# The hand-over from attention to the MLP: block 0 before the last eviction, the second matrix loaded earlier and split over 13 steps

## The chip, the core and the metric

The kernel runs on one core of a Trainium2 chip. The time is device microseconds (us) of that core for one execution; lower is better. The engines are named as the profile names them: PE (TensorE, matrix products; PEld its weight loads), DVE (VectorE), ACT (ScalarE), POOL (GpSimd) and SP (SyncE, which here only issues DMAs). Each engine runs its own program in order and waits for the others through semaphores.

## The reference

Attention with a hashed mask on 2 batches, 8 heads, 768 positions, head size 64; an MLP with a rational function on the 1536 tokens; and a gated mixture of 8 experts (one per token). The change lies where the first ends and the second begins.

```python
# attention: mask = q_bucket == k_bucket; attn = softmax(where(mask, q k^T / 8, -1e9))
x = attn_out.transpose(0, 2, 1, 3).reshape(B * S, H * D)       # 1536 x 512
h = x @ w_in                                                   # 1536 x 2048
P = a[0] + a[1] * h + a[2] * h**2 + a[3] * h**3
Q = 1.0 + abs(b[0]) * abs(h) + abs(b[1]) * h**2
g = P / (Q + 1e-06)
x2 = g @ w_out                                                 # 1536 x 512
# x2 then goes through the experts
```

## The kernel before

**Split products.** Products that need full precision are made of rounded parts: each operand is split into a rounded part (hi) and a remainder (lo), and hi x hi, hi x lo and lo x hi are summed. So x, `w_in`, g and `w_out` (the second matrix) all exist as hi and lo; ACT makes most hi parts by a copy, DVE or POOL the lo parts by a subtraction.

**Attention** takes 16 heads as 8 pairs (`PAIRS`), `par` 0 and 1 in a pair. For each head PE makes scores, transposes the probabilities and multiplies with v into `ps_o`. Then the head's x goes through a chain of engines: ACT evicts it into `x_raw` (`evict_x`, L804), POOL scales it by the rows' inverse sums (`scale_x`, L1374, which waits for a DMA of the inverses, `scale_in`), ACT rounds it into `x_st` (`x_hi`, L809), POOL makes the remainder (`lo_of_x`, L1383), and SP places both by two DMAs in `xT` (`place_x`, L300).

**The MLP** takes the tokens in 4 groups of 3 tiles and, in a group, 16 blocks of 128 hidden columns (`NF`), here called block 0 to 15. A block on PE is an up product (`mlp_up`, L577, 12 products into a bank `h_bank`) and a down product (`mlp_down`, L587, 9 products into three accumulators, one of which is `ps_o`). Between them, for block f: ACT computes the square, the absolute value and a scaled copy (`from_hidden`, L851), DVE builds Q and P (`from_hidden`, L1106: L1110, L1113, L1115), ACT a logarithm and an exponential (`first_inverse`, L859: 1/Q), DVE refines and divides (`divide`, L1118: L1123, L1125, L1129), ACT rounds g (`hi_of_g`, L872), POOL makes its remainder (`lo_of_g`, L1456). PE's step f makes the up product of block f + 3 and then the down product of block f (`mlp_step`, L645). ACT's step f does in this order: rounding of g of block f - 2, 1/Q of block f - 1, the three functions of block f. DVE's step f: division of block f - 1, Q and P of block f.

**The second matrix in the first group.** `w_out` comes in 16 pieces (256 KB each) through three buffers `x2_sb`: SP loads piece f (`load_wout`, L367), ACT rounds it (`hi_of_wout`, L867), DVE makes the remainder (`lo_of_wout`, L1132), and then the buffer is free for piece f + 3. In the first `TAIL` steps of the first group, which are written out ahead of the loop, ACT and DVE take pieces 16 f // TAIL to 16 (f + 1) // TAIL - 1 at the end of their step f (L907, L1158). From step `TAIL` on, PE, ACT and DVE are in a loop over the groups (L674, L914, L1165).

**The order around the change.** PE (L660 to L671): the end of attention's pair, up of block 0, the last attention product (`step(PAIRS, 2)`), up of 1 and 2, a wait for the eviction of `ps_o` (`x_raw_made`), then the steps. ACT (L846 to L913): rounding of x of head 14, eviction of head 15, the steps; the rounding of x of head 15 comes in step 1, and a wait for all placings (`x_out`) in step 4, since the later pieces of `wout_hi` lie over the buffers of x. DVE waits for the last attention product (L1103) before its first step. POOL: the scaling of head 15, `lo_of_g` of block 0, the remainder of x of head 15, `lo_of_g` of 1, 2, and so on. SP (L379 to L391): pieces 0 to 2, the inverses, the placing of heads 14 and 15 (each after its remainder), then pieces 3 to 15, each when its buffer is free. PE waits for the placings behind step `TAIL` (L672).

Of the kernel before, what the change touches and what calls it, by code (L numbers as in the profile page):

```python
# [26 lines left out]
def fused_kernel(nc, q, k, v, proj, w_in, w_out, mlp_a, mlp_b, w_gate, w_ogate, w1, w2, out):  # L27
# [8 lines left out]
    HEADS = NB * NH  # L36
    PAIRS = HEADS // 2
# [4 lines left out]
    GT = TH  # L42
# [18 lines left out]
    with ExitStack() as ctx:  # L61
# [184 lines left out]
        x2_rows = x2_dram.rearrange("(b p j) d -> b j p d", b=NB, p=P)  # L246
        W2C = NE // CD
        PIECES = NF
        TAIL = 10
        SPARE = 4096  # L250

        block = ctx.enter_context(nc.Block())
# [3 lines left out]
        START = 1  # L256
# [6 lines left out]
        def at(i, c):  # L263

            return (i if 0 <= c < STEPS else i + c // STEPS), c % STEPS

        def there(i, c):

            return not isinstance(i, int) or 0 <= STEPS * i + c < STEPS * PAIRS
# [3 lines left out]
        def _(sp):  # L273
# [26 lines left out]
            def place_x(i, par):  # L300
                blocks = xT[par * D:(par + 1) * D, :, :, :, :].bitcast(F32).rearrange(
                    "p c (q b g) l n -> p (c q) g b (l n)", q=NB, b=BLOCKS)
                where = bass.ds((i & (CD - 1)) * NB + ((i >> 2) & (NB - 1)), 1)
                for g in range(2):
                    sp.dma_start(blocks[:, where, g, :, :], x_st[par][g * D:(g + 1) * D, :, :, :].bitcast(F32).rearrange(
                        "p (o b) l n -> p o b (l n)", o=1)).then_inc(x_out[par], 16)
# [5 lines left out]
            def load_scale(par):  # L312
                for g in range(2):
                    sp.dma_start(scale_row[g * D:(g + 1) * D, 0:S - 1],
                                 inv_dram[par:par + 1, g:g + S - 1].to_broadcast([D, S - 1])).then_inc(scale_in, 16)
# [51 lines left out]
            def load_wout(f):  # L367
                sp.dma_start(x2_sb[f % GT][:], wout_rows[f]).then_inc(wout_in[f % GT], 16)
# [14 lines left out]
            sp.wait_ge(inv_out, 16 * HEADS)  # L383
            sp.wait_ge(x_scaled, HEADS - 1)
            load_scale(1)
            for par in range(2):
                sp.wait_ge(x_lo_made, START + HEADS - 1 + par)
                place_x(PAIRS - 1, par)
            for f in range(GT, NF):
                sp.wait_ge(wout_lo_made, f - GT + 1)  # L390
                load_wout(f)  # L391

            def store_x2(g):
                for m in range(GT):
                    if m == 1:
                        hold(sp, x2_dve, g + 1)
                    else:
                        hold(sp, x2_act, 2 * g + 1 + m // 2)
                    sp.dma_start(x2_rows[(g >> 1) & (NB - 1), (g & 1) * GT + m], x2_sb[m][:]).then_inc(x2_out[m], 16)
# [48 lines left out]
        def _(pe):  # L448
# [196 lines left out]
            def mlp_step(g, f, first=False, last=False):  # L645

                if f + 3 < NF:
                    mlp_up(g, f + 3)
                elif f < NF - 1 and not last:
                    mlp_up(g + 1, f + 3 - NF)  # L650
                mlp_down(g, f, first)
                if f == NF - 1 and not last:
                    mlp_up(g + 1, 2)
                if not first and f in (1, 3, 5):
                    turn_x2(g - 1, f // 2)
                if not first and f in (2, 4, 6):
                    tile_logits(g - 1, f // 2 - 1)
# [11 lines left out]
            pe.wait_ge(x_raw_made, START + HEADS)  # L669
            for f in range(TAIL):  # L670
                mlp_step(0, f, first=True)  # L671
            for par in range(2):  # L672
                pe.wait_ge(x_out[par], 16 * START + 32 * PAIRS)
            with pe.Fori(0, GROUPS - 1) as g:  # L674
                for f in range(TAIL, TAIL + NF):
                    mlp_step(g + f // NF, f % NF)
            for f in range(TAIL, NF - 2):
                mlp_step(GROUPS - 1, f, last=True)
# [99 lines left out]
        def _(act):  # L778
# [6 lines left out]
            def copy_qk(i, par, hb, first=False, bank=ps_p):  # L785
                act.wait_ge(qk_turned, 4 * i + 2 * par + hb + 1)
                if hb == 0 and not first:
                    act.wait_ge(qk_parts, 4 * i + 2 * par)
                    act.wait_ge(hashed, 2 * i + par)
                act.activation(qkT[:, hb * HALF:(hb + 1) * HALF], bank[:, 0:HALF], ACT.Copy).then_inc(qk_copied, 1)  # L790

            def exp_scores(i, c):

                act.wait_ge(biased, STEPS * i + c + 1)
                act.activation(probs[c % 2][:].rearrange("p (b n) -> p b n", b=2), ps_s[c % 2][:, :, 0:HALF], ACT.Exp,  # L795
                               bias=exp_bias[:, c:c + 1], scale=exp_scale[:, c:c + 1],
                               accum_out=row_sum[:, c:c + 1]).then_inc(exped, 1)

            def copy_probs(i, c):
                act.wait_ge(p_turned, 2 * (STEPS * i + c) + 2)  # L800
                act.activation(probsT[c % 4][:, TH:QT, :].rearrange("p t n -> p (t n)"), ps_t[1][:, 0:HALF],  # L801
                               ACT.Copy).then_inc(pT_hi_half, 1)

            def evict_x(i, par):  # L804
                act.wait_ge(attended, BLOCKS * (2 * i + par + 1))
                act.wait_ge(x_lo_made, START + 2 * i + par - 1)
                act.activation(x_raw[par][:], ps_o[:, 0:HALF], ACT.Copy).then_inc(x_raw_made, 1)

            def x_hi(i, par):  # L809
                act.wait_ge(x_scaled, 2 * i + par + 1)  # L810
                act.wait_ge(x_out[par], 16 * START + 32 * i)
                act.activation(x_st[par][:, :, 0, :], x_raw[par][:].rearrange("p (b n) -> p b n", b=BLOCKS), ACT.Copy).then_inc(x_hi_made, 1)

            def step(i, c):
                par, cc = c // QT, c % QT
                if there(i, c):
                    exp_scores(i, c)
                if cc in (2, 4) and there(i + 1, 0):
                    copy_qk(i + 1, par, cc // 2 - 1)
                if there(i, c - 1):  # L820
                    copy_probs(*at(i, c - 1))
                if cc == 2 and there(i, c - QT):
                    evict_x(*((i, 0) if par else (i - 1, 1)))
                if cc == 3 and there(i, c - 2 * QT) and there(i, c):
                    x_hi(i - 1, par)
# [19 lines left out]
                step(PAIRS - 1, c)  # L845
            step(PAIRS, 0)  # L846
            x_hi(PAIRS - 1, 0)
            step(PAIRS, 2)


            def from_hidden(g, f):  # L851
# [15 lines left out]
            def hi_of_wout(f):  # L867

                act.wait_ge(wout_in[f % GT], 16 * (f // GT + 1))
                act.activation(wout_hi[:, f, :], x2_sb[f % GT][:], ACT.Copy).then_inc(wout_hi_made, 1)  # L870

            def hi_of_g(g, f):  # L872
                n = NF * g + f
                act.wait_ge(g_made, n + 1)
                act.activation(g_hi[f % 4][:], num_b[f % 4][:], ACT.Copy).then_inc(g_hi_made, 1)  # L875

            def copy_outputs(g, m):

                if m == 0:
                    act.wait_ge(acc_made, (GT - 1) * g + 1)  # L880
                else:
                    act.wait_ge(down_made, NF * (g + 1))
                act.wait_ge(x2_out[m], 16 * START + 16 * g)
                act.activation(x2_sb[m][:], acc_bank[m][:], ACT.Copy).then_inc(x2_act, 1)
# [7 lines left out]
            def mlp_step(g, f, first=False):  # L892
                if not (first and f < 2):
                    hi_of_g(*((g, f - 2) if f >= 2 else (g - 1, f - 2 + NF)))
                if f == 2 and not first:
                    copy_outputs(g - 1, 0)
                    copy_outputs(g - 1, 2)
                if not (first and f < 1):
                    first_inverse(*((g, f - 1) if f >= 1 else (g - 1, NF - 1)))
                from_hidden(g, f)  # L900
                if first:
                    if f == 1:
                        x_hi(PAIRS - 1, 1)
                    if f == 4:
                        for par in range(2):
                            act.wait_ge(x_out[par], 16 * START + 32 * PAIRS)
                    for b in range(NF * f // TAIL, NF * (f + 1) // TAIL):  # L907
                        hi_of_wout(b)
                if not first and f in (5, 7, 9):
                    copy_logits(g - 1, (f - 5) // 2)  # L910

            for f in range(TAIL):
                mlp_step(0, f, first=True)  # L913
            with act.Fori(0, GROUPS - 1) as g:  # L914
                for f in range(TAIL, TAIL + NF):
                    mlp_step(g + f // NF, f % NF)
# [424 lines left out]
        def _(pool):  # L1341
# [120 lines left out]

            for f in range(NF):
                lo_of_g(0, f, first=True)
                if f == 0:
                    lo_of_x(PAIRS - 1, 1)
            with pool.Fori(1, GROUPS) as g:
                for f in range(NF):
# [86 lines left out]
```

## Time and profile before

| what | us |
|---|---|
| median of 3 runs | 824.39 |
| the three runs | 820.87, 825.80, 824.39 |
| span of the profiled execution | 820.9 |
| time of the profiled execution | 820.87 |
| attention, about | 0 to 260 |
| first MLP, about | 256 to 555 |
| routing and experts | 555 to 821 |

The profile is of one execution. Times in its rows are from the start of the span. L12 is line 12 of the kernel before; a row names engine, line, operation, and what is written from what. A product is recorded longer than the step to the next one, since products are pipelined: 12 of 0.34 us take 2.10 us. "Idle before" is what the engine sat idle just ahead of an instruction. PEclk is TensorE's granted clock as a share of 2.4 GHz. `x_sb` in a row is the buffers `x2_sb`, `w_hi` and `w_raw` belong to the experts, `ps_t` and `ps_o` are the accumulators of the down products and `ps_s` holds the up products.

### The profile page before, as it was taken

What the parts mean: (1) busy time and instruction counts of PE and PEld (TensorE: products, weight loads), DVE (VectorE), ACT (ScalarE), POOL (GpSimd) and SP (SyncE); (2) the same over time, 40 slices, a digit from 0 to 9 for tenths busy, and PEclk for the clock granted to TensorE, in tenths of its full rate; (3) what the DMA queues carried; (4) which work ended last, traced back from release to release, by engine and by line L of the source; (5) the groups of instructions that cost most, each with busy time, mean ns of one, the idle gap of its engine ahead of it and who ended that gap; (6) DMA issues with size and microseconds to landing.
All of it is one profiled execution on the core that took longest, in us unless ns stands there. A gap on an engine that the chain in (4) does not pass through costs nothing.

```text
span 820.9 us, 16572 instructions
## 1 busy us (share of the span) xinstructions
PE 785.3 (96%) x5050; PEld 678.1 (83%) x5050; DVE 662.0 (81%) x1101; ACT 589.6 (72%) x1046; POOL 347.6 (42%) x319
## 2 busy tenths in 40 slices
PE   8999999999998799999999999996999999999995
PEld 6888888888887688999899999976788888888884
DVE  5777777777785899788877878767899999999982
ACT  5666766767666688776676777642799988988973
POOL 5365565564643213222222222211356765565452
PEclk9999999999999999999999999997899999999999
DMA  5666786786644320100010010044782113516930
GB/s 128 141 149 159 164 180 145 174 179 146 157 98 117 109 77 2 39 1 0 0 38 0 0 38 0 1 142 165 273 288 80 38 51 111 170 45 213 373 124 1
DMA packets 75236, 88.64 MB, mean 108 GB/s; under 512 B 34355, under 2 KB 51459, under 8 KB 75204
## 3 DMA queue, kind: packets, MB, share of 16 engines
q1 hardware_dynamic: 72004, 80.11, 35.6%
q0 software_dynamic: 3040, 8.13, 3.0%
q8 instruction: 17, 0.28, 0.1%
q14 instruction: 15, 0.12, 0.1%
q10 hardware_dynamic: 160, 0.00, 0.0%
HBM read 108.82 MB, written 8.18 MB: 143 GB/s over the span
## 4 chain that ended last, share of the span: by engine, by line
PE 85%; DVE 7%; ACT 2%; issue 2%; DMA 2%; POOL 1%; DVEq 0%; SPq 0%; POOLq 0%; ACTq 0%
PE ps_s L583 14%; PE ps_t L751 13%; PE ps_s L728 13%; PE ps_t L601 9%; PE ps_o L510 9%; PE ps_t L496 7%; PE ps_o L601 4%; PE ps_s L481 4%; PE ps_s L483 3%; PE ps_s L737 2%; PE ps_p L459 2%; PE ps_p L466 1%; DVE mask_st L1014 1%; PE ps_o L715 1%; PE ps_p L642 1%
## 5 line engine op out<-in xcount | busy, mean ns | idle before, releaser
L1460 POOL TENSOR_TENSOR g_lo<-num_b,g_hi 128x384 fp32r<-128x384 f32 x64 | 65.8, 1028 | 217.3 <-ACT g_hi L875 128.1
L583 PE MATMUL ps_s<-xT,win_hi 128*128 (+1 forms) x512 | 133.0, 340 | 0.0
L1019 DVE TENSOR_REDUCE row_max<-ps_s 128x1 f32<-128x768 f32 x96 | 91.0, 948 | 44.9 <-PE ps_s L483 44.8
L1296 DVE TENSOR_TENSOR w_lo<-w_raw,w_hi 128x1024 fp32r<-128x1024 f32 x76 | 124.9, 1701 | 2.3 <-ACT w_hi L930 0.6
L795 ACT ACTIVATE probs<-ps_s,exp_bias,exp_scale 128x768 f32<-128x768 f32 x96 | 95.4, 993 | 9.1 <-DVE exp_bias L1031 8.9
L583 PEld LDWEIGHTS ps_s<-xT,win_hi 128*128 128x128 f32 x512 | 92.7, 189 | 3.8 <-issue 0.3
L801 ACT ACTIVATE probsT<-ps_t 128x384 f32<-128x384 f32 x96 | 47.3, 492 | 60.4 <-PE ps_t L496 60.4
L583 PE MATMUL ps_s<-xT,win_lo 128*128 (+1 forms) x256 | 86.2, 337 | 0.0
L496 PE MATMUL ps_t<-ident,probs 128*128 128x128 f32 x576 | 80.3, 276 | 0.9 <-DVE probsT L1045 0.9
L510 PE MATMUL ps_o<-probsT,v_raw 128*64 128x128 f32 x1152 | 76.3, 277 | 1.9 <-DVE probsT L1045 1.9
L930 ACT ACTIVATE w_hi<-w_raw 128x1024 fp32r<-128x1024 f32 x76 | 76.5, 1062 | 0.8 <-DMA w_raw<-in_moe_w_dram 0.6
L510 PEld LDWEIGHTS ps_o<-probsT,v_raw 128*64 128x64 f32 x1152 | 62.8, 137 | 16.9 <-issue 12.0
L938 ACT ACTIVATE w_hi<-w_raw 128x1024 fp32r<-128x1024 f32 x76 | 75.0, 1062 | 1.7 <-DMA w_raw<-in_moe_w_dram 1.6
L481 PE MATMUL ps_s<-k_mask,q_mask 76*128 76x384 f32 x192 | 73.8, 384 | 1.4 <-ACT qkT L790 0.9
L496 PEld LDWEIGHTS ps_t<-ident,probs 128*128 128x128 f32 x576 | 65.3, 140 | 8.1 <-issue 4.1
L1304 DVE TENSOR_TENSOR w_lo<-w_raw,w_hi 128x1024 fp32r<-128x1024 f32 x57 | 66.2, 1212 | 5.6 <-ACT w_hi L938 5.4
L1123 DVE SCALAR_TENSOR_TENSOR num_b<-num_b,coef,den_b 128x384 f32<-128x384 f32 x64 | 40.2, 629 | 32.9 <-ACT den_b L865 31.2
L483 PE MATMUL ps_s<-k_cross,q_cross 128*128 128x384 f32 x192 | 65.3, 340 | 0.0
L728 PE MATMUL ps_s<-w_hi,xgT_hi 128*128 128x512 f32 x152 | 61.7, 406 | 1.7 <-DVE xgT_lo L1309 1.7
L751 PE MATMUL ps_t<-w_hi,hT_hi 128*128 128x512 f32 x152 | 60.7, 399 | 1.2 <-issue 1.2
L1045 DVE COPY probsT<-ps_t 128x384 f32<-128x384 f32 x96 | 52.9, 551 | 9.9 <-PE ps_t L496 8.5
L728 PE MATMUL ps_s<-w_hi,xgT_lo 128*128 128x512 f32 x152 | 60.0, 395 | 0.0
(210 smaller groups left out, 1959.6 us busy)
## 6 DMA issues: line engine op xcount, KB each, us to landing
w_raw<-in_moe_w_dram SPq DMA_DIRECT2D x152, 512.0 KB
xT<-x_st SPq DMA_DIRECT2D x32, 192.0 KB, 3.7
scale_row<-row_inverse_scratch SPq DMA_DIRECT2D x32, 191.8 KB, 3.7
win_raw<-in_moe_w_in_dram SPq DMA_DIRECT2D x16, 256.0 KB, 3.9
x_sb<-in_moe_w_out_dram SPq DMA_DIRECT2D x16, 256.0 KB, 2.8
qk_raw<-in_q_dram SPq DMA_DIRECT2D x16, 192.0 KB, 3.2
qk_raw<-in_k_dram SPq DMA_DIRECT2D x16, 192.0 KB, 3.8
v_raw<-in_v_dram SPq DMA_DIRECT2D x16, 192.0 KB, 3.3
```

The lines of the kernel that those rows point to most:

```text
L481: pe.matmul(ps_s[slot][:, hb, 0:HALF], q_mask[par][0:KR, j * P:(j + 1) * P], k_mask[par][0:KR, cols], start=True, stop=False)
L483: mm = pe.matmul(ps_s[slot][:, hb, 0:HALF], q_cross[par][:, j * P:(j + 1) * P], k_cross[par][:, cols], start=False, stop=True)
L496: mm = pe.transpose(ps_t[hb][:, t * P:(t + 1) * P], probs[c % 2][:, col:col + P], ident[:])
L510: mm = pe.matmul(ps_o[g * D:(g + 1) * D, b * P:(b + 1) * P], v_raw[par][:, t, :], probsT[(QT * par + 2 * b + g) % 4][:, t, :], start=(t == ...
L583: mm = pe.matmul(h_bank[f % 4], a[w], xT[:, c, blocks, l, :], start=(c == 0 and n == 0), stop=(c == CD - 1 and n == 2))
L601: mm = pe.matmul(acc_bank[m][:], a[:, rows], b[:, f, :], start=(f == 0 and n == 0), stop=(f == NF - 1 and n == 2))
L728: mm = pe.matmul(h_slot[b], x[:, c, :], w[par][:, c, cols], start=(c == 0 and n == 0), stop=(c == CD - 1 and n == 2))
L751: mm = pe.matmul(y_ps[:], a[:, f, :], b[:, f, :], start=(f == 0 and n == 0), stop=(f == NE - 1 and n == 2))
L795: act.activation(probs[c % 2][:].rearrange("p (b n) -> p b n", b=2), ps_s[c % 2][:, :, 0:HALF], ACT.Exp, bias=exp_bias[:, c:c + 1], scale= ...
L930: act.activation(w1_hi[par][:, c, :], w1_raw[:, c, :], ACT.Copy).then_inc(w1_hi_made, 1)
L1019: dve.tensor_reduce(row_max[:, c:c + 1], ps_s[c % 2][:, :, 0:HALF], AX.XY, ALU.max).then_inc(maxed, 1)
L1296: dve.tensor_tensor(w1_lo[par][:, c, :], w1_raw[:, c, :], w1_hi[par][:, c, :].bitcast(F32), ALU.subtract).then_inc(w1_lo_made, 1)
```

## The change

`TAIL` goes from 10 to 13, so the 16 pieces are split one per step, but two in steps 4, 8 and 12 (before: two in six of ten steps). The last eviction goes on ACT from ahead of step 0 into step 0, behind the three functions of block 0. ACT's rounding of the last x goes from step 1 to step 3, POOL's remainder of it from behind `lo_of_g` of block 0 to behind that of block 2. SP loads pieces 3 to 6 ahead of the last placing. ACT's wait for the placings goes from step 4 to step 7. Nothing else changes; no operation is added or taken away.

```diff
-        TAIL = 10
+        TAIL = 13
...
-            for par in range(2):
-                sp.wait_ge(x_lo_made, START + HEADS - 1 + par)
-                place_x(PAIRS - 1, par)
+            sp.wait_ge(x_lo_made, START + HEADS - 1)
+            place_x(PAIRS - 1, 0)
             for f in range(GT, NF):
                 sp.wait_ge(wout_lo_made, f - GT + 1)
                 load_wout(f)
+                if f == 2 * GT:
+                    sp.wait_ge(x_lo_made, START + HEADS)
+                    place_x(PAIRS - 1, 1)
...
             x_hi(PAIRS - 1, 0)
-            step(PAIRS, 2)
...
                 if first:
-                    if f == 1:
+                    if f == 0:
+                        step(PAIRS, 2)
+                    if f == 3:
                         x_hi(PAIRS - 1, 1)
-                    if f == 4:
+                    if f == 7:
                         for par in range(2):
                             act.wait_ge(x_out[par], 16 * START + 32 * PAIRS)
...
                 lo_of_g(0, f, first=True)
-                if f == 0:
+                if f == 2:
                     lo_of_x(PAIRS - 1, 1)
```

## Rows read from the trace of the kernel before

**Rows 1.** Busy time of each engine over the span, part 1 of the page
```profile
PE 785.3 (96%) x5050; PEld 678.1 (83%) x5050; DVE 662.0 (81%) x1101; ACT 589.6 (72%) x1046; POOL 347.6 (42%) x319
```

**Rows 2.** Stretches: length, busy PE PEld DVE ACT POOL, granted clock, DMA share, GB/s
```profile
275.00:280.00 5.00, 3.92 (x11) 3.19 (x12) 4.15 (x8) 4.94 (x11) 1.98 (x2) 0.66 0.22 52
...
310.00:314.00 4.00, 4.00 (x14) 3.37 (x13) 3.77 (x8) 3.32 (x7) 1.01 (x1) 0.57 0.00 0
314.00:538.00 224.00, 224.00 (x1174) 203.77 (x1173) 180.00 (x321) 159.46 (x322) 52.21 (x51) 1.00 0.03 11
```

**Rows 3.** PE in order of time: start, us, instruction, [idle before <-releaser]
```profile
252.13 0.88 PE L510 MATMUL ps_o<-probsT,v_raw 128*64 128x128 f32 x12 [1.30 <-DVE probsT L1045]
...
267.70 0.47 PE L601 MATMUL ps_t<-wout_hi,g_hi 128*128 128x512 f32 x1 [1.63 <-issue]
...
276.08 0.77 PE L601 MATMUL ps_t<-wout_hi,g_hi 128*128 128x512 f32 x1 [3.97 <-issue]
...
309.35 0.47 PE L601 MATMUL ps_t<-wout_hi,g_hi 128*128 128x512 f32 x1 [1.94 <-issue]
```

**Rows 4.** Who waited for whom from 250 to 310 us (total, times, longest)
```profile
ACT wout_hi L870 <- DMA x_sb<-in_moe_w_out_dram: 8.7, 3, 4.9
...
SPq L305 <- POOL x_st L1387: 9.6, 1, 9.6
```

**Rows 5.** The chain that ended last, 258 to 267 us: start, us, what
```profile
258.16 1.49 PE ps_o L510 x24
...
260.16 0.38 ACT den_b L854
...
261.57 0.51 ACT wout_hi L870
...
264.56 0.41 ACT x_st L812
...
266.01 0.42 ACT g_hi L875
...
266.60 0.99 POOL g_lo L1460
```

**Rows 6.** The same chain, 303 to 333 us
```profile
303.32 3.39 DMA x_sb<-in_moe_w_out_dram
...
315.31 1.39 PE ps_t L601 x6
...
317.39 2.10 PE ps_s L583 x12
...
332.05 1.39 PE ps_t L601 x6
```

**Rows 7.** VectorE (DVE) in order of time, 261 to 296 us
```profile
261.12 0.62 DVE L1110 SCALAR_TENSOR_TENSOR inv_b<-den_b,coef,inv_b 128x384 f32<-128x384 f32 x1 [5.69 <-ACT inv_b L855]
...
262.77 0.68 DVE L1135 TENSOR_TENSOR wout_lo<-x_sb,wout_hi 128x512 fp32r<-128x512 f32 x1
263.37 0.61 DVE L1123 SCALAR_TENSOR_TENSOR num_b<-num_b,coef,den_b 128x384 f32<-128x384 f32 x1
...
264.55 0.56 DVE L1129 SCALAR_TENSOR_TENSOR num_b<-inv_b,num_b 128x384 f32<-128x384 f32 x1
...
266.67 2.89 DVE L1135 TENSOR_TENSOR wout_lo<-x_sb,wout_hi 128x512 fp32r<-128x512 f32 x2
...
286.41 0.61 DVE L1123 SCALAR_TENSOR_TENSOR num_b<-num_b,coef,den_b 128x384 f32<-128x384 f32 x1
...
290.46 0.60 DVE L1123 SCALAR_TENSOR_TENSOR num_b<-num_b,coef,den_b 128x384 f32<-128x384 f32 x1
...
295.11 0.61 DVE L1123 SCALAR_TENSOR_TENSOR num_b<-num_b,coef,den_b 128x384 f32<-128x384 f32 x1
```

**Rows 8.** GpSimd (POOL) in order of time, 252 to 262 us
```profile
252.18 1.20 POOL L1381 TENSOR_TENSOR x_raw<-x_raw,scale_row 128x384 f32<-128x384 f32 x1
...
261.36 1.46 POOL L1381 TENSOR_TENSOR x_raw<-x_raw,scale_row 128x384 f32<-128x384 f32 x1 [4.20 <-DMA scale_row<-row_inverse_scratch]
```

## The prediction

> **What bounds the kernel now.** The page's first part is read first: PE is busy for 96% of the span and no other engine for more than 83% [rows 1]. That says where to look, not what a stage waits for, so the stretches come next. From 314 to 538 us, most of the first MLP, PE is busy for 224.00 of 224.00 us at clock 1.00, while DVE has 44 us and ACT 65 us to spare [rows 2]. Whatever PE gets done earlier before 314 us is therefore passed on in full, since nothing in that stretch waits for a clock on the wall. The change works just ahead of it, where attention hands over to the MLP. There PE's order of time shows three pauses, each in front of a down product: 1.63 us before the block 0 product at 267.70, 3.97 us before block 1's at 276.08, and 1.94 us before block 8's at 309.35 [rows 3]. After the second and third the granted clock is a mean of 0.66 and 0.57 over the next 5 and 4 us [rows 2], a mixture of the levels 1.2 and 2.4 GHz.
>
> The waits and the chain tell why. ACT waited 8.7 us in three places for a piece of the second matrix, up to 4.9 us at once [rows 4], and whatever ACT owes (the rounding of the next g) queues behind that wait. Pieces 3 and later were late because SP stood 9.6 us in front of the last placing, waiting for POOL's remainder of x [rows 4], with those loads behind it. Ahead of block 0 the chain runs through ACT: the last attention product, the eviction of x, the three functions of block 0 from 260.16, a piece of the matrix at 261.57, x's rounding at 264.56, the rounding of g at 266.01, POOL's remainder at 266.60 [rows 5], then PE.
>
> **The ideal and the room.** A block costs PE 9 down and 12 up products. The chain has a down at 315.31, an up at 317.39 and the up takes 2.10: 2.08 + 2.10 = 4.18 us a block [rows 6]. Before the down of block 0, PE falls idle at 267.70 - 1.63 = 266.07 [rows 3]; products are pipelined, so with work at hand the next would have begun some 0.1 earlier, at 265.96. From there the down of block 13, which stands at 332.05 [rows 6], could come at 265.96 + 13 x 4.18 = 320.30. The room is 11.75 us. The three pauses are 1.63 + 3.97 + 1.94 = 7.5 of it. Most of the other 4.2 is the two stretches at a low clock: block 8 took 315.31 - 309.35 = 5.96 instead of 4.18 [rows 3, 6], so one fall of the clock costs 1.8.
>
> **Part 1, block 0 ahead of the eviction.** The up product of block 0 ends where the attention product begins, 258.16 [rows 5]. ACT sat idle until that attention product ended at 259.65. Its three functions (261.57 - 260.16 = 1.41 us [rows 5]) now run from 258.2 to 259.6, in that idle time. The eviction then starts at 259.67 as before, so what waits for it (the scaling on POOL, which waited for its DMA until 261.36 [rows 8], and PE's third accumulator) is not later. DVE still waits for the end of attention in its program. Its block 0 work starts at 259.67 instead of 261.12 [rows 7]. Nothing is added to ACT here; it is an exchange of order.
>
> I now follow DVE, by D(f), the start of its first division step (L1123) in block f. From its first operation to D(0) it took 263.37 - 261.12 = 2.25 [rows 7], so D(0) = 261.92 without interference. ACT's exponential, which D(0) needs, is ready: after the eviction, which ends at 260.16, a piece of the matrix (0.51 [rows 5]), a logarithm and an exponential, by the three functions (1.41) about 0.5 each, give 261.7. From D(f) to PE's down: 264.55 - 263.37 = 1.18 to the last division, 0.57 for it and 0.03 to ACT's rounding, which takes from 266.01 to 267.70 through POOL to PE, 1.69 [rows 3, 5, 7]; together 3.47. It holds if ACT stands free.
>
> **The meeting of DVE and POOL.** A remainder of the matrix on DVE (L1135) takes 0.68 alone, but the pair at 266.67 took 2.89 beside two POOL operations [rows 7]: (2.89 - 1.36) / 2 = 0.77, call it 0.8, for each POOL operation met. The new order makes one such meeting that was not there: piece 0's remainder would now come at 261.3, and POOL's scaling starts at 261.36 [rows 8]. I charge 0.8: D(0) = 262.72, the down of block 0 may start at 266.19, 0.23 after PE is ready. The ends are 0 and the whole POOL operation, 1.20 alone [rows 8].
>
> The Trainium skill (SBUF — State Buffer, section "SBUF: two separate sides") says that DVE with two SBUF inputs and GpSimd take a shared port pair as "an exclusive lock, not a bandwidth split". By it the two meetings (this one and the one of part 2) cost 1.2 and 1.0 instead of 0.8 each, and the sum below would be 9.9 instead of 10.5.
>
> **Part 2, x's rounding later.** ACT's rounding of x (0.41 [rows 5]) goes from block 1 to block 3, POOL's remainder from behind block 0 to behind block 2. In block 1 this frees the 0.41 on ACT. In block 3 ACT has it hidden: its work there ends 3.9 us after the last division step of block 1 (about 0.5 each for DVE's first operation, the logarithm and the exponential, 1.41 for the three functions, 0.41, 0.51), and the next g comes 4.05 after it. POOL's remainder of x now follows the remainder of g in block 2, at about 274.4, when DVE comes to piece 3: one more meeting, 0.8 (from 0 to 1.0, by the like operation at 266.60 [rows 5]).
>
> **Part 3, loads ahead of the placing.** Pieces 3 to 6 no longer wait for x's remainder, but only for their buffer, which DVE's remainder of the piece three before frees. The load takes 3.39 from issue [rows 6]. Piece 3 is issued at 262 to 263 and needed by ACT at about 271; piece 4 at 267, needed at 274.7; piece 5 at 271, needed at 275.3; piece 6 at 276, there at 279.5, needed at about 280: the closest, with some 0.5 to 1 us. The placing, two DMAs, now stands behind piece 6's load, so at about 277, landing by 281. Queued behind it is piece 7, whose buffer is free only at 280. Who waits for the placing: ACT at block 7, about 289, and PE at its loop, after 317. It has 8 us of cover; beyond that each late us would be a us of ACT. Every wait of ACT for a piece should go, and the pause at 309.35 with them.
>
> **Part 4, thirteen steps.** Sixteen pieces over 13 steps make ten blocks of one, three of two (blocks 4, 8, 12). DVE's block with one took 290.46 - 286.41 = 4.05, with two 295.11 - 290.46 = 4.65 [rows 7]. Thirteen cost 10 x 4.05 + 3 x 4.65 = 54.45 (with block 0's counted alike), PE's 13 x 4.18 = 54.34. DVE and PE run level, so what DVE loses by a meeting and hasn't in hand stays lost.
>
> **The sum.** D(f) + 3.47 against PE's own 4.18 steps, the later counting: block 0 at 266.19; block 1 at 270.37 (PE); block 2 at 274.55 (PE); block 3 at 279.14 (DVE, the second meeting); block 4 at 283.79 (DVE, two pieces); then PE, until block 8 at 300.59 and block 12 at 317.39 (DVE, each by 0.08); block 13 at 321.57. Before it was 332.05 [rows 6]: 10.5 us earlier, with pauses of at most 0.5 left. Without meetings it would be the whole 11.75. The loop's edge moves from block 10 to 13 on three engines; I see no pause at it, and cost it at nothing, under ACT's idle time (65 us spare [rows 2]).
>
> The profiled execution lasted 820.87 (its span is 820.9, with nothing to speak of around it), the fastest of three. The same sum against it gives 810.4. The three have the median 824.39, and for this I forecast 824.39 - 10.5 = **813.9 us**.
>
> **Rivals.** *B, DVE becomes the bound.* If POOL also meets DVE in the three double blocks, 3 x 0.8 = 2.4, and one pause grows long enough for the clock to fall (1.8, from above), the gain is 10.5 - 4.2 = 6.3: 818.1. For it: DVE and PE are level. Against: in the steady steps POOL runs while DVE reads PSUM, and the step of 4.05 holds it already.
>
> *C, the loads stay late.* One pause as at 309.35 (1.94) survives with its clock fall (1.8): gain 6.8, 817.6. For it: piece 6 is close. Against: the margins in the other pieces.
>
> *D, slower by the clock.* If the small pauses that remain, one per block, made the granted clock fall each time, 13 x 1.8 = 23.4 us would be lost: 837.3. It decides from the sixth fall (6 x 1.8 = 10.8, more than 10.5). Against it: behind the pauses of 1.30 at 252.13 and 1.63 at 267.70 no fall is seen [rows 3]; only those of 3.97 and 1.94 had one.
>
> *E, given back.* PE is earlier, but a later stage ends at the same time: 824. Against it are the full 224 us [rows 2].
>
> **How the numbers follow.** Forecast 0.66, B 0.20, C 0.05, D 0.04, E 0.05. About 1% (8.2 us) can be told from no change. The forecast and a quarter of B, less the forecast's lower edge, are faster by more: 0.68. The rest of B, C and E are within 1%: 0.28. Slower 0.04. The range runs from the whole room counted from below the median, 824.39 - 11.75 = 812.6, and 3 us below, as the fastest execution lay 3.5 below the median, 809.5; up to beyond B and C, 820.
>
> **What would show it.** Right: ACT's three functions of block 0 start at about 258.2, ahead of the eviction at 259.67; no wait of ACT for a piece over 0.5; the downs of blocks 0, 4 and 13 near 266.2, 283.8 and 321.6; clock 1.00 from 260 to 320; piece 0's remainder or the division behind it stretched beside POOL's scaling at 261.36. Wrong: a pause over 1 us before a down, a clock under 0.9 in any 5 us of this stretch, ACT waiting for the placing in block 7, or PE idle between 322 and 530.

## The result, and the profile after

The changed kernel took **814.69 us** (median of 4 runs, 813.40 to 815.32), the kernel before beside it 822.84 (4 runs); the ratio is 0.9904 with a 95% interval of 0.9884 to 0.9924. On another chip later it was 813.78 against 823.74, ratio 0.9874 (0.9855 to 0.9892). It is faster by about 1%, some 8 to 10 us. The forecast was 813.9, the range 809.5 to 820.0.

Two words on the base. With the changed kernel every run's time stood beside its span: 1.7 to 2.0 us lie outside the span. So the 820.87 us that the texts above take for the profiled execution is most likely another run, and the profiled one took about 822.9. And the kernel before, run 55 more times beside the experiments, has medians of 822.7 to 823.7: the 824.39 of three runs was about 1.5 high. Both change the level, not the sum that was made within the span. The spans are 820.9 and 811.4: 9.5 us.

The part of the profile's page that [rows 1] answers to:

```profile
PE 782.8 (96%) x5050; PEld 676.2 (83%) x5050; DVE 660.4 (81%) x1101; ACT 590.2 (73%) x1046; POOL 348.1 (43%) x319
```

PE's 96% is the same as before, with 9.5 us less span; a share of busy time could not have shown this change.

PE in order of time, the down products that had a pause in front (lines 601 and 583 of before are 603 and 585 here; [rows 3]):

```profile
266.95 0.47 PE L603 MATMUL ps_t<-wout_hi,g_hi 128*128 128x512 f32 x1 [0.40 <-issue]
...
284.42 0.47 PE L603 MATMUL ps_t<-wout_hi,g_hi 128*128 128x512 f32 x1 [0.22 <-issue]
```

Two pauses of 0.40 and 0.22 are left of 1.63, 3.97 and 1.94. The waits from 250 to 325 us, which answer to [rows 4], no longer hold a wait of ACT for a piece of the matrix; ACT's largest is now for DVE's division, twelve times, 7.6 us in sum, and it hides behind PE:

```profile
ACT g_hi L876 <- DVE num_b L1132: 7.6, 12, 1.5
...
PE ps_t L603 <- issue: 0.6, 2, 0.4
```

The stretches that were slow before ([rows 2]) with the one behind (length, busy PE PEld DVE ACT POOL, granted clock, DMA share, GB/s):

```profile
275.00:280.00 5.00, 4.96 (x26) 4.28 (x25) 4.93 (x8) 4.31 (x10) 2.30 (x2) 1.00 0.50 131
...
310.00:315.00 5.00, 5.00 (x27) 4.43 (x26) 4.93 (x10) 4.52 (x9) 1.02 (x1) 1.00 0.00 0
...
320.00:530.00 210.00, 210.00 (x1104) 191.00 (x1103) 170.00 (x304) 150.61 (x306) 50.20 (x49) 1.00 0.03 12
```

The clock is 1.00 throughout. The chain that ended last ([rows 6]; start, us, what) now runs through PE nearly alone:

```profile
258.64 1.46 PE ps_o L512 x24
...
284.20 0.22 issue
...
322.40 1.39 PE ps_t L603 x6
```

The last attention product stands 0.48 later than before (258.16), so positions are compared from PE's first up product. From its start to the start of block 13's down product, the **hand-over stage**, it took 76.09 us before and 65.96 after, by PE's order of time: 10.1 us gained, of which the span keeps 9.5 (0.5 of the difference is that later start, 0.1 lies behind the stage).

The two places where DVE meets POOL (DVE, then POOL, in order of time; [rows 7, 8]):

```profile
260.15 0.62 DVE L1113 SCALAR_TENSOR_TENSOR inv_b<-den_b,coef,inv_b 128x384 f32<-128x384 f32 x1 [4.24 <-PE ps_o L512]
...
261.80 0.68 DVE L1138 TENSOR_TENSOR wout_lo<-x_sb,wout_hi 128x512 fp32r<-128x512 f32 x1
262.40 1.58 DVE L1126 SCALAR_TENSOR_TENSOR num_b<-num_b,coef,den_b 128x384 f32<-128x384 f32 x1
...
275.33 1.37 DVE L1126 SCALAR_TENSOR_TENSOR num_b<-num_b,coef,den_b 128x384 f32<-128x384 f32 x1
```

```profile
261.78 1.79 POOL L1384 TENSOR_TENSOR x_raw<-x_raw,scale_row 128x384 f32<-128x384 f32 x1 [4.13 <-DMA scale_row<-row_inverse_scratch]
...
274.81 1.47 POOL L1390 TENSOR_TENSOR x_st<-x_raw,x_st 128x384 fp32r<-128x384 f32 x1
```

DVE starts block 0 at the end of attention, and its division L1126, else 0.6, takes 1.58 beside POOL's scaling and 1.37 in block 3 beside POOL's remainder of x. ACT and SP did what the change says:

```profile
258.68 0.49 ACT L855 ACTIVATE den_b<-ps_s 128x384 f32<-128x384 f32 x1 [2.19 <-PE ps_s L585]
...
260.15 0.49 ACT L809 ACTIVATE x_raw<-ps_o 128x384 f32<-128x384 f32 x1
```

```profile
262.51 13.25 SPq L368 DMA_DIRECT2D x_sb<-in_moe_w_out_dram  x4
276.31 1.28 SPq L305 DMA_DIRECT2D xT<-x_st  x2
```

ACT's functions of block 0 begin ahead of the eviction at 260.15; four loads go out from 262.51 on, and the placing at 276.31 behind them.

### The profile page after: what moved, and what is told of

Its sections match the earlier page's. It is cut to its first block, busy times and chain, and to the rows that moved or that the text cites. A ratio compares the mean times of both kernels' runs of the same rounds, so it can differ in the third digit from the quotient of the medians.

```text
span 811.4 us, 16548 instructions
## 1 busy us (share of the span) xinstructions
PE 782.8 (96%) x5050; PEld 676.2 (83%) x5050; DVE 660.4 (81%) x1101; ACT 590.2 (73%) x1046; POOL 348.1 (43%) x319
## 4 chain that ended last, share of the span: by engine, by line
PE 91%; DVE 4%; issue 1%; ACT 1%; POOL 1%; DMA 1%; DVEq 0%; POOLq 0%
PE ps_s L585 17%; PE ps_t L753 13%; PE ps_s L730 13%; PE ps_t L603 10%; PE ps_o L512 9%; PE ps_t L498 8%; PE ps_o L603 5%; PE ps_s L483 4%; PE ps_s L485 4%; PE ps_s L739 2%; PE ps_p L461 2%; PE ps_p L468 1%; DVE mask_st L1017 1%; PE ps_o L717 1%; PE ps_p L644 1%
## 5 line engine op out<-in xcount | busy, mean ns | idle before, releaser
L1126 DVE SCALAR_TENSOR_TENSOR num_b<-num_b,coef,den_b 128x384 f32<-128x384 f32 x64 | 41.6, 650 | 27.8 <-ACT den_b L866 26.1
L855 ACT ACTIVATE den_b<-ps_s 128x384 f32<-128x384 f32 x64 | 31.1, 486 | 39.8 <-PE ps_s L585 39.8
```

## The experiments

The measure is the hand-over stage in each profile (the tables give each down's place from PE's order of time), and the times against the kernel before, run beside them on the same chip.

| kernel | steps | block 0 first | loads first | x rounded late | stage, us | median, us | ratio to before (95%) |
|---|---|---|---|---|---|---|---|
| before | 10 | no | no | no | 76.09 | 822.7 to 823.7 | 1 |
| e1 | 10 | yes | no | no | 72.73 | 822.04 | 0.9991 (0.9974 to 1.0008) |
| e2 | 10 | no | yes | no | 71.05 | 818.98 | 0.9961 (0.9946 to 0.9976) |
| e9 | 10 | yes | yes | no | 72.07 | 818.93 | 0.9948 (0.9928 to 0.9969) |
| e3 | 10 | yes | yes | yes | 71.98 | 821.79 | 0.9991 (0.9978 to 1.0003) |
| e10 | 13 | no | no | no | 66.72 | 814.85 | 0.9916 (0.9889 to 0.9942) |
| e4 | 13 | no | yes | yes | 66.44 | 814.43 | 0.9900 (0.9874 to 0.9927) |
| e5 | 13 | yes | no | no | 66.01 | 814.95 | 0.9911 (0.9883 to 0.9938) |
| e6 | 13 | yes | yes | no | 65.98 | 815.43 | 0.9909 (0.9880 to 0.9937) |
| changed | 13 | yes | yes | yes | 65.96 | 814.69 | 0.9904 (0.9884 to 0.9924) |

One thing in the table matters most: every kernel with ten steps has a stage of 71 to 76, every kernel with thirteen one of 66.0 to 66.7.

**e1, block 0 first, alone.**

```diff
# the kernel before
             x_hi(PAIRS - 1, 0)
-            step(PAIRS, 2)
...
                 if first:
+                    if f == 0:
+                        step(PAIRS, 2)
                     if f == 1:
```

> The kernel before with only the first part of the change: ACT's three functions of block 0 ahead of the last eviction. The measure is the hand-over stage, from PE's first up product of block 0 to the down product of block 13: 76.2 us before (332.05 - 255.87), 66.05 with the whole change (322.40 - 256.35). Theory (the late pieces of the second matrix set the pauses at blocks 1 and 8): the pause ahead of block 0 shrinks by about 1, POOL's remainder of x and with it the placing and piece 3 come about 1.2 earlier, and the stage takes 75.0, with the pauses at blocks 1 and 8 and both falls of the clock still there; time about 1.2 less than before, not to be told from no change. Rival (every part is worth the pause that it removes, and block 0's order is the main one): 73 or less. Second rival (the gain at block 0 is taken back at block 1, since piece 3 is not earlier): 76.2.

Measured: stage 72.73; the time is not to be told from before. PE's down products with a pause in front:

```profile
267.20 0.47 PE L601 MATMUL ps_t<-wout_hi,g_hi 128*128 128x512 f32 x1 [0.55 <-issue]
...
275.43 0.47 PE L601 MATMUL ps_t<-wout_hi,g_hi 128*128 128x512 f32 x1 [3.80 <-issue]
...
308.10 0.47 PE L601 MATMUL ps_t<-wout_hi,g_hi 128*128 128x512 f32 x1 [1.35 <-issue]
```

Block 0's pause falls from 1.63 to 0.55, and block 1's stays (3.80, with a fall of the clock to 0.69 from 275 to 280), as the theory has it. The stage is 2.3 shorter than the 75.0 of the theory, and its figure is the rival's (73 or less), but block 0 is not the reason: block 8's pause is 1.35 instead of 1.94 (ACT stood 1.69 for the last piece, in the kernel before 2.17), and this time no fall of the clock, 1.6, follows it. That is 2.2 at a place that the edit does not touch. The first part hangs on the loads, and alone it buys nothing that the times show.

**e2, loads first, alone.**

```diff
# the kernel before, SP
-            for par in range(2):
-                sp.wait_ge(x_lo_made, START + HEADS - 1 + par)
-                place_x(PAIRS - 1, par)
+            sp.wait_ge(x_lo_made, START + HEADS - 1)
+            place_x(PAIRS - 1, 0)
             for f in range(GT, NF):
                 sp.wait_ge(wout_lo_made, f - GT + 1)
                 load_wout(f)
+                if f == 2 * GT:
+                    sp.wait_ge(x_lo_made, START + HEADS)
+                    place_x(PAIRS - 1, 1)
```

> The kernel before with only SP's order changed: pieces 3 to 6 ahead of the last placing, still ten steps, x's rounding and the eviction as before. Theory: the pause of 3.97 at block 1 and its fall of the clock go; block 0's pause of 1.6 stays; DVE's six blocks with two pieces now bind, and the last piece is still late at block 8, since its buffer comes free only one step ahead: a pause of about 2.4 with a fall of the clock. Stage 72.7 (71.0 without the fall), time 3.5 to 5 less than before. Rival (the order of the loads is all that the pauses hang on): stage 67, the time of the whole change.

Measured: stage 71.05, with pauses of 1.64, 0.93, 1.47 and 1.34 ahead of blocks 0, 1, 3 and 8 and no fall of the clock; 818.98 against 822.74. The theory's figure without the fall. Four pauses of middle size took the place of three.

**e9, both orders with ten steps** (the diffs of e1 and e2 together).

> The kernel before with two parts together: block 0 ahead of the eviction and pieces 3 to 6 ahead of the last placing; ten steps and the early rounding of x stay. It is the changed kernel with the early rounding (65.98 us of stage) but with ten steps. Theory, formed after the first eight runs (the split over thirteen steps carries nearly the whole gain, and the two orders little without it): DVE's six blocks with two pieces and the last piece's late buffer leave pauses at blocks 1, 3 and 8: stage 70.5, about 4.5 more than with thirteen steps; time about 4.5 less than before. Rival (the two orders carry most, and ten steps cost only what DVE needs more than PE, 2.3): stage 68.3.

Measured: stage 72.07, 818.93 against 822.93, ratio as given. Its pauses:

```profile
266.57 0.47 PE L603 MATMUL ps_t<-wout_hi,g_hi 128*128 128x512 f32 x1 [0.55 <-issue]
...
271.94 0.47 PE L603 MATMUL ps_t<-wout_hi,g_hi 128*128 128x512 f32 x1 [0.94 <-issue]
...
281.98 0.47 PE L603 MATMUL ps_t<-wout_hi,g_hi 128*128 128x512 f32 x1 [1.48 <-issue]
...
305.29 0.47 PE L603 MATMUL ps_t<-wout_hi,g_hi 128*128 128x512 f32 x1 [1.95 <-issue]
```

The places are the theory's (1, 3 and 8); the last pause of 1.95 had a fall of the clock behind it (0.68 from 305 to 310), which is the 1.6 over the expected 70.5. Ahead of blocks 3 and 8 ACT stood 1.12 and 2.12 us for pieces 7 and 15. Ahead of block 1 no load is late; there DVE's two pieces of step 1 took 2.31 beside POOL's remainder of x, and ACT stood 1.86 for DVE's division. The two orders together are worth 4 us of stage; the whole change, with the split, 10.

**e3, the changed kernel with ten steps.**

```diff
# the changed kernel
-        TAIL = 13
+        TAIL = 10
...
-                    if f == 7:
+                    if f == 5:
                         for par in range(2):
```

> The changed kernel with the sixteen pieces split over ten steps again (ACT's wait for the placings at step 5, so that it still stands ahead of the pieces that lie over x). Theory: DVE needs 4 x 4.05 + 6 x 4.65 = 44.1 for ten blocks where PE needs 41.8, and the last piece's buffer comes free too late for step 9, so ACT stands on that load and block 8's down waits about 2.4, with a fall of the clock of 1.8: stage 71.3 (69.5 without the fall), time 3.5 to 5 more than the changed kernel. Rival (DVE does the same sixteen pieces either way, and catches up behind them): stage 66 to 66.5, the time of the changed kernel.

Measured: stage 71.98, 821.79 against 822.74: the gain is gone. The size was near the expected 71.3, the place was not: the one long pause, 4.25, lies ahead of block 3. ACT in order of time shows the wait, SP its cause:

```profile
281.21 0.63 ACT L871 ACTIVATE wout_hi<-x_sb 128x512 fp32r<-128x512 f32 x1 [4.66 <-DMA x_sb<-in_moe_w_out_dram]
```

```profile
261.40 9.80 SPq L368 DMA_DIRECT2D x_sb<-in_moe_w_out_dram  x4
276.29 1.28 SPq L305 DMA_DIRECT2D xT<-x_st  x2
277.62 18.94 SPq L368 DMA_DIRECT2D x_sb<-in_moe_w_out_dram  x8
```

In ten steps, step 4 wants pieces 6 and 7. Piece 7 is the first behind the placing, the placing waits for x's remainder, which the late rounding has put behind block 2, and so piece 7 went out at 277.62 and ACT stood 4.66 for it. The late rounding fits thirteen steps only.

**e10, thirteen steps alone.** One number of the kernel before is changed.

```diff
# the kernel before
-        TAIL = 10
+        TAIL = 13
```

> The kernel before with nothing but thirteen steps instead of ten; eviction, rounding, placing, loads and ACT's wait in step 4 as before. Theory (the split carries nearly the whole gain): piece 3 is needed only in step 3, about when it lands, though it is issued behind the placing; the pauses at blocks 1 and 8 and both falls of the clock go; only block 0's pause of about 1 stays: stage 66.8 (66.4 to 67.3), time 7 to 9 less than before, the changed kernel within what can be told. Rival (as the prediction put it, each pause needs its own part of the change, and the loads behind the placing keep the pause of 3.97 at block 1): stage 70 to 72, with at least one fall of the clock.

Measured: stage 66.72, 814.85 against 822.93, ratio 0.9916 (0.9889 to 0.9942). All pauses that are left:

```profile
266.95 0.47 PE L601 MATMUL ps_t<-wout_hi,g_hi 128*128 128x512 f32 x1 [1.13 <-issue]
...
271.67 0.47 PE L601 MATMUL ps_t<-wout_hi,g_hi 128*128 128x512 f32 x1 [0.33 <-issue]
```

Why the loads need no help is seen in ACT's rounding of piece 3, first in the kernel before, then in this one, which loads it behind the placing all the same:

```profile
273.76 0.63 ACT L870 ACTIVATE wout_hi<-x_sb 128x512 fp32r<-128x512 f32 x1 [4.87 <-DMA x_sb<-in_moe_w_out_dram]
```

```profile
273.12 0.63 ACT L870 ACTIVATE wout_hi<-x_sb 128x512 fp32r<-128x512 f32 x1 [0.16 <-DMA x_sb<-in_moe_w_out_dram]
```

The piece comes no earlier to speak of (273.76 and 273.12). But with ten steps it is wanted in step 2, and ACT stood 4.87 for it; with thirteen it is wanted in step 3, a block later, and ACT stood 0.16. The same holds at the end: in ten steps the last piece is wanted one step after its buffer's last user, in thirteen two steps after. ACT's waits for pieces were 8.7 us in the kernel before and are 0.2 here. The one number also leaves DVE two double steps among the first ten where it had six; how much of the 9.4 us comes from this and how much from the later want, no run separates.

**e4, the eviction first again.** The changed kernel with `step(PAIRS, 2)` back behind `x_hi(PAIRS - 1, 0)` and out of step 0.

> The changed kernel with the first part undone: the last eviction ahead of block 0's three functions on ACT. Theory (most of what the earlier start of block 0 gains is taken by DVE's meeting with POOL's scaling): DVE starts block 0 1.45 later, but its division no longer stands beside POOL's scaling, so it is only about 0.5 later than in the changed kernel; all that hangs on DVE follows: stage 66.5, within 0.6 of the changed kernel. Rival (no price for the meeting): DVE's whole 1.45 is lost, since DVE and PE run level: stage 67.5.

Measured: stage 66.44, 814.43 against 822.74. POOL's scaling, and DVE up to piece 0 and the division behind it:

```profile
260.96 1.44 POOL L1383 TENSOR_TENSOR x_raw<-x_raw,scale_row 128x384 f32<-128x384 f32 x1 [4.22 <-DMA scale_row<-row_inverse_scratch]
```

```profile
260.70 0.62 DVE L1112 SCALAR_TENSOR_TENSOR inv_b<-den_b,coef,inv_b 128x384 f32<-128x384 f32 x1 [5.69 <-ACT inv_b L857]
261.23 0.55 DVE L1115 TENSOR_TENSOR num_b<-num_b,ps_s 128x384 f32<-128x384 f32 x1
261.81 0.61 DVE L1117 SCALAR_TENSOR_TENSOR num_b<-num_b,coef,ps_s 128x384 f32<-128x384 f32 x1
262.35 0.68 DVE L1137 TENSOR_TENSOR wout_lo<-x_sb,wout_hi 128x512 fp32r<-128x512 f32 x1
262.95 0.61 DVE L1125 SCALAR_TENSOR_TENSOR num_b<-num_b,coef,den_b 128x384 f32<-128x384 f32 x1
```

The division takes 0.61 here, against 1.58 in the changed kernel. DVE starts later, and POOL's scaling now falls beside the two operations that read PSUM (`ps_s`), which keep their 0.55 and 0.61; the scaling itself, begun while L1112 ran, takes 1.44 instead of 1.20. The first part is worth 0.5, not 1.45.

**e5, loads behind the placing and x rounded early.** The changed kernel with the SP code of before, `x_hi` back in step 1 and `lo_of_x` behind block 0.

> The changed kernel with the parts on loads and rounding undone: all pieces from the fourth behind the last placing, ACT's rounding of x in step 1, POOL's remainder behind block 0; block 0 first and thirteen steps stay. Theory (with one piece a step, piece 3 is needed only in step 3, when a load issued at about 269.7 has landed): ACT waits about 1 for piece 3 once, and PE, whose down of block 2 has that in hand, pauses little: stage 66.0 to 66.8. Rival (the order of the loads is what removed the pause of 3.97): stage 69 to 71, with a fall of the clock.

Measured: stage 66.01, 814.95 against 822.66. PE's and ACT's waits:

```profile
PE ps_t L601 <- issue: 0.7, 2, 0.4
...
ACT wout_hi L869 <- DMA x_sb<-in_moe_w_out_dram: 0.2, 1, 0.2
```

ACT waits 0.2 for one piece. With block 0 first and thirteen steps, the order of loads and placing is worth nothing.

**e6, x rounded early.** Only `x_hi` in step 1 and `lo_of_x` behind block 0 again.

> The changed kernel with only the rounding of x put back: ACT's in step 1, POOL's remainder behind block 0. Theory (one meeting of DVE and POOL is exchanged for another, at piece 1 instead of behind piece 3): a pause of about 0.3 at block 1, none at block 3, the same sum: stage 66.0 within 0.3. Rival (ACT's 0.41 in step 1 was worth something by itself): 66.5 or more.

Measured: stage 65.98, 815.43 against 822.66; a pause of 0.31 at block 1 instead of those at 3 and 4. The late rounding is an exchange, as expected.

**e7, no scaling on POOL.** The scaling of the last head's x is done on 6 of 384 columns; the rest of that head's x stays unscaled.

```diff
# the changed kernel, POOL
+                if few:
+                    x, factors = x[:, :, 0:2], factors[:, :, 0:2]
                 pool.tensor_tensor(x, x, factors, ALU.mult).then_inc(x_scaled, 1)
...
-            scale_x(PAIRS - 1, 1)
+            scale_x(PAIRS - 1, 1, few=True)
```

> The changed kernel with POOL's scaling of the last head's x done on only two of 128 columns of each of its three blocks, so that the rest of that head's x stays unscaled: the POOL operation is then too short to hold DVE. Theory (DVE and POOL hold each other up): DVE's first division step of block 0, 1.58 long in the changed kernel, takes its 0.6, DVE is 0.9 to 1.0 earlier from there on, and the pauses at blocks 0, 3 and 4 go: stage 65.0. Rival (the 1.58 has another cause, as ACT's exponential coming late): 66.0.

Measured: stage 65.24, 813.13 against 822.66.

```profile
261.38 0.69 DVE L1138 TENSOR_TENSOR wout_lo<-x_sb,wout_hi 128x512 fp32r<-128x512 f32 x1
261.99 0.61 DVE L1126 SCALAR_TENSOR_TENSOR num_b<-num_b,coef,den_b 128x384 f32<-128x384 f32 x1
```

The division that took 1.58 takes 0.61, right behind the same piece 0. So it was POOL's scaling that held it, for 0.97. The pause at block 0 and the lost 0.2 at block 3 went; block 4's 0.24 stayed, which is the 0.2 between 65.0 and 65.24.

**e8 and e12, two pieces ahead.** ACT and DVE stand idle ahead of the last attention product; pieces 0 and 1 are rounded and split there, and the other 14 over steps 1 to 12. e11 is the changed kernel again, on e12's chip.

```diff
# the changed kernel, ACT (DVE the same with the remainders, ahead of its wait for attention)
             x_hi(PAIRS - 1, 0)
+            for b in range(EARLY):
+                act.wait_ge(wout_in[b], 16)
+                act.activation(wout_hi[:, b, :], x2_sb[b][:], ACT.Copy).then_inc(wout_hi_made, 1)
...
+        def pieces(f):
+            left, steps = NF - EARLY, TAIL - 1
+            return range(EARLY + left * (f - 1) // steps, EARLY + left * f // steps) if f else range(0)
```

> A version that may beat both: the changed kernel with pieces 0 and 1 rounded on ACT and split on DVE while both stand idle ahead of the last attention product (their places in memory are free by then), none in step 0, and the other fourteen over steps 1 to 12, with two in steps 6 and 12. Theory: DVE's first division step of block 0 still meets POOL's scaling but starts 0.6 earlier; block 0's pause of 0.40 and block 4's of 0.22 go; the two pieces less leave DVE ahead of PE but for the last block; stage 65.0, 1.0 less than the changed kernel, too little for the times to tell from it. Rival (DVE is not what holds PE any more): 66.0.

> The changed kernel itself, beside the version with two early pieces on one chip, so that their times can be set against each other. Stage 66.0; ratio to the kernel before 0.990 (0.988 to 0.992) as in the first measurement.

> The version with pieces 0 and 1 split in the idle time ahead of the last attention product, again, beside the changed kernel on the same chip. Theory: its stage of 65.2 against 66.0 is passed on, so its median lies 0.8 below the changed kernel's; by the spread of single times (some 2 us) this stays within what can be told apart. Rival (the stage's gain is lost behind it): the same median or a higher one.

Measured: e8 has a stage of 65.17 and 813.56 us (ratio 0.9895, 0.9872 to 0.9918). On one chip e12 has 65.26 and 813.12 (ratio 0.9871, 0.9847 to 0.9895), e11 66.01 and 813.78 (0.9874, 0.9855 to 0.9892). In e8 the two remainders lie in idle time, and the division meets POOL as before:

```profile
256.30 1.77 DVE L1117 TENSOR_TENSOR wout_lo<-x_sb,wout_hi 128x512 fp32r<-128x512 f32 x2 [1.13 <-ACT wout_hi L858]
...
261.26 1.49 DVE L1139 SCALAR_TENSOR_TENSOR num_b<-num_b,coef,den_b 128x384 f32<-128x384 f32 x1
```

The stage is 0.8 shorter, and the medians differ by 0.7, within the spread of single runs (e12: 811.98 to 816.61). A better order, but nothing that the times can tell.

**What stays open.** Stage and time do not agree in all kernels: e1's stage is 3.4 shorter than that of before and its time 0.7, e3's 4.1 and 0.95. Behind the stage (span less the start of block 13's down) lie 489.0 us in the profile of before, 491.2 in e1's and 491.7 in e3's. The traces show two places there that differ, in code that is the same in all kernels. At the end of the first MLP PE pauses for 2.04 or 2.05 us in all fourteen profiles, and in five of them (e3, e4, e6, e7, e10) the clock falls behind it, so that the routing starts some 1.6 later. And the load that gathers the first rows for the experts lands sooner or later. Both can be seen in the chains, first of the kernel before, then of e6:

```profile
547.41 2.31 PE ps_t L616 x9
...
568.25 5.58 DMA xg<-mlp_out_scratch,slot_gather
```

```profile
537.52 3.11 PE ps_t L618 x9
...
559.94 6.53 DMA xg<-mlp_out_scratch,slot_gather
```

In e3's profile the fall is 1.6 and the gather 0.75 of the 2.7 that it has more than before behind the stage; in e1's the gather is 0.9 of the 2.2, and 1.2 lie behind it. So a single profile can hide a gain of this size or add to it. Why the medians of ten runs of e1 and e3 show so little of the shorter stage stays open.

## Why the prediction was right

- **The sum.** It put block 13's down 65.77 us behind the first up (321.57 - 255.80); 65.96 was measured. 10.5 us were forecast for the stage, 10.1 came, and 9.5 in the span. The forecast of 813.9 lies as near as 0.8 under the result by luck, since two errors offset each other: its base was 1.5 high, and the medians moved by 8.15 (by the interval 6.3 to 9.5) where 10.5 were forecast. A small slip is in the sum itself: it sets starts of the chain (315.31, 332.05) against starts of PE's order of time (309.35, 267.70). In PE's order those two downs start at 315.14 and 331.89, so the room and the gain were 0.16 too large (10.3 forecast), block 8 took 5.79, and a fall of the clock costs 1.6, not 1.8. The range's lower edge, 812.6 less 3, would be 809.6.
- **PE bound behind it** [rows 2]: right. From 320 to 530 PE is busy for 210.00 of 210.00 us, and the gain is passed on. Rival E fell.
- **The meetings.** Their places were right, both of them, and their price was under-sized: 0.8 each, against 0.97 by e7 (1.58 - 0.61) and about 0.87 in block 3 (1.37 - 0.61, and 0.1 in the piece before it). The 0.8 came from a meeting with a remainder of g, 0.99 [rows 5], and one of x, about 1.0; the scaling is longer, 1.20 [rows 8], and 0.8 x 1.20 / 0.99 would have been 0.97. The upper ends, 1.2 and 1.0, were too high. POOL's scaling, begun at 261.78 beside piece 0, is recorded at 1.79 instead of 1.20 and ends at 263.57; DVE's division ends at 263.98, 0.41 later, where it needs 0.61 alone. The rule of the Trainium skill (SBUF — State Buffer, section "SBUF: two separate sides"), that the two take turns and do not share, fits these rows nearly: by the recorded times the two overlap by 0.2, and DVE lost 0.97, not the whole 1.20. By the rule the sum was 9.9, by the row 10.5; 10.1 lies between.
- **The pauses left.** The sum had delays of 0.23, 0.41 and 0.47 at blocks 0, 3 and 4. Measured in the same way they are 0.51 (block 0's down stands 266.95 - 256.28 = 10.67 behind the first up, and PE was to be ready at 265.96 - 255.80 = 10.16; 0.40 of it is recorded as idle), 0.2 and 0.47 (block 4 came 4.65 behind block 3, not 4.18): the first was put too low, the second too high. No clock fell: rivals C and D did not come, nor did B: in the double blocks 8 and 12 the step stayed near 4.2.
- **Which part brings it.** Here the reasons were wrong, though the sum was right. Part 3 says of the loads that ACT's waits go because pieces 3 to 6 no longer wait for x's remainder, and part 4 gives the split only DVE's price. e10 and e5 show the other way round: the split alone brings 9.4 of the 10.1 us with the loads behind the placing (the times do not tell it from the whole change: ratios 0.9916 and 0.9904), and with the split the order of the loads brings 0.0 (e5 against e6). The step that failed is the reading of [rows 4]: "late" was taken as a matter of when the load is issued, while it was just as much one of when the piece is wanted. The step at which each piece is needed was worked out only for the new order, not for the old one, where six of ten steps want two pieces. That double steps also cost DVE is in part 4, and e9's pause at block 1 shows it.
- **The first part** was charged rightly in the sum. By itself (e4 against the changed kernel) it is worth 0.5, since what DVE gains by starting 1.45 earlier goes to the meeting.

## What to carry to other kernels

When an engine waits for a load, write down for each piece when it lands and in which step it is wanted; moving the want by one step did here what moving the load was meant to do, at no cost that the times show. When a change has several parts that all aim at one pause, the profile's sum can be right and its shares wrong, as here: runs of single parts (one of them one number) told which to keep. And where two engines run level, as DVE and PE do here, a short delay of the one becomes a pause of the other, so what is brought forward has to be checked for whom it will meet.

## What the runs showed of the hardware

- A pause of PE is followed by a fall of its clock only in part of the cases: in the hand-over after 3.97, 3.80 and 4.25 us always, after 1.94 and 1.95 both times, after 1.13, 1.34, 1.35, 1.47, 1.48, 1.63 and 1.64 never; and after the 2.04 at the end of the first MLP in five of fourteen profiles, with the same code in all. One fall costs about 1.6 us (the prediction took 1.8): block 3 to 4 took 5.82 in e3, block 8 to 9 took 5.80 in e9, instead of 4.19.
- A DVE operation with two inputs in SBUF can lose nearly the whole of a POOL operation beside it: the division 0.97 of 1.20, in block 3 0.87 of 1.01. In the changed kernel piece 0 and the scaling began together (261.80 and 261.78); piece 0 kept its 0.68, and the division behind it paid. DVE's operations that read PSUM keep their 0.55 and 0.61 beside POOL's remainders of g, and beside the scaling in e4.
- The time of a run is 1.7 to 2.2 us more than its span, in every run of every kernel here.
